# A cap of two loads under way on SyncE, and two moves at the end of a recurrence

### What is the reference?

```python
def _attn_ref(r, k, v, w, a, b):
    ...
    for t in range(S):
        ...
        y[:, :, t] = np.einsum('bhd,bhde->bhe', rt, state)
        Sa = np.einsum('bhde,bhe->bhd', state, at)
        state_decay = state * wt[:, :, None, :] - np.einsum('bhd,bhe->bhde', Sa, bt)
        state = state_decay + np.einsum('bhd,bhe->bhde', vt, kt)
    return y

def _moe_ref(x, w_in, conv_w, w_out):
    h = np.maximum(x @ w_in, 0.0)
    ...
    gate = 1.0 / (1.0 + np.exp(-conv_out))      # conv_out: 3 taps along the tokens
    return (h * gate @ w_out)

def _moe2_ref(x, w_ch1, w_ch2):
    X = np.fft.fft(np.fft.fft(x, axis=1), axis=2)
    u = x + np.real(X)
    ...
    ch = np.maximum(un @ w_ch1, 0.0) @ w_ch2     # un: u with mean 0 and variance 1 in each row
    return u + ch
```

### Which lines change?

`load` now issues every load of the steps. Before it issues one, SyncE waits until the load before the last one has landed. In LAST the job `rows:0:0:1` stands ahead of the last three `y` jobs. The small Sigmoid activation moves from the start of the channel part to the job `late` of the recurrence.

```diff
-st:0:1:1 xt:0:0:1 st:0:1:3 y:0:1:1 y:0:1:2 y:0:1:3 rows:0:0:1
+st:0:1:1 xt:0:0:1 st:0:1:3 rows:0:0:1 y:0:1:1 y:0:1:2 y:0:1:3
 ...
     @block.sync
     def _(sp):
+        sent = {}
+        on_way = []
+
+        def load(done, to, data):
+
+            if len(on_way) >= 2:
+                sp.wait_ge(*on_way[-2])
+            sent[done.name] = sent.get(done.name, 0) + 16
+            on_way.append((done, sent[done.name]))
+            sp.dma_start(to, data).then_inc(done, 16)
+
 ...
-            sp.dma_start(rt[:, c, :, :, :].rearrange("p n k t -> p (n k t)"), dram["rt"][g, c]).then_inc(s_rt[c], 16)
-            sp.dma_start(zt[:, c, :, 0:C], dram["vt"][g, c].rearrange("p (n t) -> p n t", t=C)).then_inc(s_vt[c], 16)
+            load(s_rt[c], rt[:, c, :, :, :].rearrange("p n k t -> p (n k t)"), dram["rt"][g, c])
+            load(s_vt[c], zt[:, c, :, 0:C], dram["vt"][g, c].rearrange("p (n t) -> p n t", t=C))
 ...
-                sp.dma_start(w_in[:, cols], dram["w"][g, :, cols]).then_inc(s_w[b], 16)
+                load(s_w[b], w_in[:, cols], dram["w"][g, :, cols])
 ...
```

```diff
+            if stage == "late":
+                nc.scalar.activation(inv_d[0:1, 0, 0:1], ident[0:1, 0:1], ACT.Sigmoid)
 ...
-        nc.scalar.activation(sg[0:1, 0:1], ident[0:1, 0:1], ACT.Sigmoid)
```

More of the change, by code:

```diff
@@ L323, in load_a @@
                     fill_of(sp, ("akv", g - 1, 0, NB - 1))
-            sp.dma_start(at[:, :, :].rearrange("p n t -> p (n t)"), dram["a"][g]).then_inc(s_a, 16)
+            load(s_a, at[:, :, :].rearrange("p n t -> p (n t)"), dram["a"][g])
         def load_kb(g, b):
@@ L332, in load_kb @@
             n = PAIRS // NB * 4 * C
-            sp.dma_start(kb[:, 4 * b:4 * b + 4, :, :, :].rearrange("p n c k t -> p (n c k t)"),
-                         dram["kb"][g, :, n * b:n * b + n]).then_inc(s_kb[b], 16)
+            load(s_kb[b], kb[:, 4 * b:4 * b + 4, :, :, :].rearrange("p n c k t -> p (n c k t)"),
+                         dram["kb"][g, :, n * b:n * b + n])
         def load_v(g):
@@ L338, in load_v @@
                 fill_of(sp, ("akv", g - 1, 0, NB - 1))
-            sp.dma_start(v_tok[:, :, :].rearrange("p h d -> p (h d)"), dram["v"][g]).then_inc(s_v, 16)
+            load(s_v, v_tok[:, :, :].rearrange("p h d -> p (h d)"), dram["v"][g])
         def load_rows(half):
```

### What does the profiler show before the change?

How to read it: one execution, slowest core, us unless ns; L and a number is a source line. 1 busy time by engine, 2 the same in 40 slices (tenths; PEclk the granted TensorE clock), 3 DMA queues, 4 the chain that set the end, 5 groups by cost and what they waited for, 6 DMA issues and landing times.

```text
span 902.5 us, 26307 instructions
## 1 busy us (share of the span) xinstructions
PE 828.8 (92%) x11117; PEld 794.5 (88%) x11117; DVE 611.4 (68%) x1219; ACT 409.5 (45%) x785; POOL 169.0 (19%) x170
## 2 busy tenths in 40 slices
PE   1789879979989989999898999999999999999998
PEld 1679779879888888988798899999999999999998
DVE  7987877977877887643586648656487554875522
ACT  2566346345338337453464347523475244752311
POOL 2260570471371380331000000000000000000000
PEclk9779998998899898999999999999999999999999
DMA  9851664664673672447950100002000020000000
GB/s 309 245 191 50 235 207 145 217 219 143 209 236 131 213 246 63 107 137 241 348 226 1 46 9 23 1 2 75 1 23 1 1 75 20 4 1 1 23 23 23
DMA packets 58677, 100.79 MB, mean 112 GB/s; under 512 B 28529, under 2 KB 40562, under 8 KB 54898
## 3 DMA queue, kind: packets, MB, share of 16 engines
q1 hardware_dynamic: 58052, 98.86, 33.2%
q10 hardware_dynamic: 510, 0.25, 0.1%
HBM read 76.40 MB, written 22.70 MB: 110 GB/s over the span
## 4 chain that ended last, share of the span: by engine, by line
PE 42%; DVE 7%; ACT 1%; issue 1%; DVEq 0%; ACTq 0%
PE inv L1439 20%; PE psum L1501 10%; PE psum L1467 8%; PE psum L1521 2%; DVE stats L1308 1%; PE psum L1537 1%; DVE hid L1254 1%; DVE res L1299 1%; DVE tok L1310 1%; DVE xn L1243 1%; DVE res L1300 1%; DVE moments L1309 0%; PE psum L1430 0%; DVE cross L1294 0%; DVE cross L1293 0%
## 5 line engine op out<-in xcount | busy, mean ns | idle before, releaser
L1439 PE MATMUL inv<-xn,w 128*128 128x384 f32 x640 | 124.7, 338 | 0.2 <-DVE xn L1243 0.2
L1439 PEld LDWEIGHTS inv<-xn,w 128*128 128x128 f32 x640 | 110.6, 188 | 0.5 <-DVE xn L1243 0.5
L1439 PE MATMUL inv<-xs,w 128*128 128x384 f32 x504 | 93.7, 339 | 3.6 <-PEq L1655 2.3
L1439 PEld LDWEIGHTS inv<-xs,w 128*128 128x128 f32 x504 | 88.7, 191 | 4.2 <-issue 4.2
L1467 PE MATMUL psum<-w,gs 128*128 128x320 f32 x576 | 88.9, 310 | 0.1
L762 PE MATMUL bank<-at,kb 64*64 64x64 f32 x1536 | 55.1, 243 | 35.3 <-DMA xi<-in_xi 19.3
L1467 PEld LDWEIGHTS psum<-w,gs 128*128 128x128 f32 x576 | 86.2, 188 | 0.7 <-DVE gs L1249 0.7
L762 PEld LDWEIGHTS bank<-at,kb 64*64 64x64 f32 x1536 | 49.6, 153 | 39.8 <-DMA xi<-in_xi 19.3
L564 DVE TENSOR_TENSOR inv<-inv,outer 128x31 f32<-128x31 f32 (+15 forms) x186 | 64.9, 349 | 6.4
L562 DVE TENSOR_TENSOR outer<-low,inv 128x31 f32<-128x31 f32 (+15 forms) x186 | 62.5, 336 | 5.2
L1501 PE MATMUL psum<-w,hid 128*128 128x320 f32 x360 | 59.9, 311 | 2.3 <-DVE res L1318 1.3
(11 more groups left out here) (135 smaller groups left out, 1634.8 us busy)
## 6 DMA issues: line engine op xcount, KB each, us to landing
kb<-in_kb SPq DMA_DIRECT2D x24, 512.0 KB, 7.0
rt<-in_rt SPq DMA_DIRECT2D x12, 1024.0 KB, 7.0
w_in<-in_tables SPq DMA_DIRECT2D x13, 499.0 KB, 3.7
high_scratch<-w_in SPq DMA_DIRECT2D x13, 499.0 KB, 4.5
low_scratch<-w_in SPq DMA_DIRECT2D x13, 499.0 KB, 3.8
at<-in_a SPq DMA_DIRECT2D x6, 1024.0 KB, 5.4
zt<-in_vt SPq DMA_DIRECT2D x12, 512.0 KB, 8.9
w_in<-in_w SPq DMA_DIRECT2D x18, 260.0 KB, 4.0
```

The lines of the kernel that those rows point to most:

```text
L1439: last = mm(ps[bank][:, 0:HALF], a[:, 128 * f:128 * f + 128], y[:, HALF * half:HALF * (half + 1)], start=(i == 0), stop=(i == len(every) - 1))
```

### How long did it take before?

| what | value |
|---|---|
| median of three runs | 911.54 us (910.42 to 913.17) |
| profiled execution, its own time | 904.38 us |
| span of the profile | 902.5 us |
| granted TensorE clock, mean of the span | 0.958 |
| TensorE matmul busy | 828.8 us (92%) |
| VectorE busy | 611.4 us (68%) |
| ScalarE busy | 409.5 us (45%) |
| GpSimd busy | 169.0 us (19%) |
| DMA over the span | 100.79 MB, mean 112 GB/s |

### What was expected?

The prediction took TensorE's idle time at the seam and the start as what changes, with TensorE nearly always busy after the seam: 911.5 - 2.0 + 1.8, about 911.3 us, range 907.5 to 915.0.

### Did it help?

Run time went up by 1.2%.

The change makes the kernel slower. The median of 20 runs is 916.04 us, against 907.89 us for 20 runs of the kernel before; the ratio is 1.0115, with a 95% interval of 1.0092 to 1.0139, or about 10.4 us of 908. (The 911.54 us ahead of the prediction was the median of the first three of these runs.)

The account below looks back on a forecast made before the run.

Parts of the forecast that it names:

- I put that at about 1.8 us: At the start, SyncE waits out delays between small loads of w and kb before xi; about 1.8 us lost.
- carried on, as forecast: The start's loss of about 1.8 us was to persist, with VectorE nearly fully busy behind it.
- Taking xi for what gates the start: At the start, TensorE and ScalarE were said to begin when xi has landed, at 19.29 us before the change.
- I take the cap as free there: In the later steps, loads are issued singly behind other waits, so the cap was to cost nothing.
- The way to a slower end that the prediction named: The cap also delays w and kb in each step, about 0.8 us in five steps, making 915.3 us.
- the gain of 2.0 us: At the seam between blocks, earlier cast and subtract end TensorE's 2.29 us idle wait; about 2.0 us off the path.
- the table load: A load of 1.28 us beside TensorE's own matmuls of half 1; moving it was worth about nothing more.

### Why was the prediction wrong?

The prediction was 911.3 us and no clear difference, from 2.0 us gained at the seam between the blocks, 1.8 us lost at the start, and nothing lost in the steps between. Measured is 1.15% slower, about 10.4 us.

**The main cause is the cap at the start of the kernel.** There the transfers are the limit. With all inputs queued the DMA engines moved 296 GB/s in the first 20 us; with two loads under way they moved 223. TensorE's first matmul came 5.25 us later, and so did VectorE's first solve. With the cap at the start alone (and the moves at the seam kept) the kernel was 0.83% slower than before (0.40 to 1.25), 7.5 us; with the cap everywhere but at the start 0.34% (-0.09 to 0.77), 3.1 us; the mean of the first is 5.3 us (1.4 to 9.2) above that of the second. The depth of the cap sets how late the start is: with one, two and four loads under way and with no cap (moves kept) the first 20 us ran at 135, 223, 289 and 306 GB/s, and the first solve began at 50.5, 38.0, 33.3 and 32.1 us.

**The step that failed: "I put that at about 1.8 us", the price of the start.** The place and the mechanism were right: delays waited out between small loads ahead of xi, an input that TensorE and ScalarE need to begin, and then a late w for the next step. The loss was also carried on, as forecast. The size was wrong: 5.25 us at the first solve, 5.99 at the second (70.11 us against 64.12), and 7.5 us (3.6 to 11.3) in the time with the cap at the start alone. The prediction put a price on a few delays. It should have asked whether two loads keep the DMA engines full, and the first scan gave the answer: VectorE could begin on the first 260 KB load 2.74 us after its issue. Two of them per 2.74 us are about 194 GB/s, an estimate from that row, and the page of before showed 309 GB/s in its first slice. The Trainium skill, "DMA: Bandwidth & Descriptors", section "Anatomy of one DMA — SWDGE (gpsimd) path", states for DMAs issued by GpSimd a fixed part of about 2.0 us, mostly completion, and bytes over 436 GB/s on top. By that page, as an estimate, a load of 260 KB takes 2.6 us, two in turn run at about 204 GB/s and one at about 102. The 2.74 us here, for a load issued by SyncE, are near that; the runs measured 223 and 135 GB/s, over a mix of sizes up to 1 MB and with some transfers outside the cap.

**Taking xi for what gates the start was too narrow.** The prediction had TensorE and ScalarE begin when xi has landed. With xi issued ahead of kb (the inputs that are scaled before TensorE's first matmuls), it landed 9 us sooner, and the first solve began only 1.8 us sooner and the second at the same time as in the changed kernel. The kernel took 916.84 us, with no gain to be seen: kb, w and then the next step's a were late in its stead. In the changed kernel some 2.0 MB were missing by 40 us.

**"I take the cap as free there", in the later steps, failed as well.** The reason given was that loads are issued singly there. They are not: SyncE issues three loads of kb right behind each other, in 2.87 us in the kernel before and in 6.09 with the cap. GpSimd's waits for kb were 9.6 to 10.6 us without a cap in the steps or with four loads, 19.7 to 21.4 with two, and 68.5 with one, where TensorE then waited 80.6 us for GpSimd and the kernel took 999.71 us. With two loads the cost is 3.1 us by the run with the cap in the steps alone, with an interval that includes zero. The way to a slower end that the prediction named was this one, at 4.0 us; the larger share came from the start instead.

**At the seam the wait was read rightly, but the gain of 2.0 us is not seen in the time.** The prediction took 2.0 us off by issuing the cast and subtract ahead of the last outputs, and had TensorE nearly always busy from there on. TensorE's idle time at the meeting of the engines did fall, from 2.29 to 0.64 us, and the table load hid in ScalarE's idle time as forecast. But TensorE's next wait, for ScalarE's activation, grew from 1.31 to about 2.2 us, and in the kernel after the granted clock was 0.60 behind it. From the last matmuls of the recurrence to the end of the third group of the first projection it is 16.29 us in the kernel after, against 17.06 before: 0.8 us gained. With both moves and no cap the stretch up to the third group was 2.1 us shorter: 1.43 us at the meeting, and 0.66 net behind it, where 24 matmuls took 4.40 us in place of 5.98 and the next wait grew. The time with the moves alone was 0.9999 of before (0.9955 to 1.0042), so the 2.0 us are neither shown nor excluded.

What stays open: how the 10.4 us divide between start and steps to the microsecond. That the start has the larger share rests on the times of the runs, and no one trace shows it. The kernel after was 9.6 us behind before at its third solve (136 us of before's time) and 3.0 behind at its fifth (276 us), while the granted clocks differed both ways: 0.76 against 0.88 from 40 to 110 us of either trace, 0.94 against 0.87 from 190 to 270. The trace with the cap everywhere but at the start began its first solve 1.0 us ahead of before, and still came to the last matmuls of the recurrence 7.1 us behind it (the kernel after 7.4).

### What carries over to other kernels?

In this kernel a cap on loads under way was a cap on the rate, of about the bytes under way over one load's time from issue to landing: 194 GB/s by that estimate for two loads, 223 measured. Work that quotient out from the trace before setting a cap, and leave the start, where every engine waits for its inputs, uncapped or deep (here four loads were enough: 289 GB/s, and 0.26% over before, -0.23 to 0.75). When many loads together are late, as here, bringing one forward only changes which one is waited for.

### What did the runs show of the hardware?

The gain at the seam can be taken back by TensorE's clock. In the kernel after, a stretch in which TensorE was idle for more than half the time is followed by one at a mean granted clock of 0.60, near the lower of its two levels, with TensorE full of work; the stretches of the timeline:

```profile
448.00:452.00 4.00, 1.76 (x10) 1.47 (x9) 2.77 (x4) 2.15 (x4) 0.00 (x0) 0.98 0.98 395
452.00:456.00 4.00, 4.00 (x16) 4.00 (x16) 2.91 (x3) 1.80 (x4) 0.00 (x0) 0.60 1.03 417
```

The 32 matmuls there took 7.36 us. With the moves alone, after an idle stretch of the same length (2.23 us), the clock stayed at 1.00 and the same 32 took 5.82 us. Of the seven traces with both moves, four show these 32 matmuls at 7.36 to 7.38 us and three at 5.79 to 5.82. In the kernel before they took 5.79, but there the clock was low a group earlier, behind the 2.29 us of idle time at the meeting of the engines, and 24 matmuls took 5.98 us in place of 4.40:

```profile
440.00:444.00 4.00, 4.00 (x17) 4.00 (x16) 1.31 (x2) 1.94 (x4) 0.00 (x0) 0.63 0.97 353
```

The same code at this place thus differs by 1.5 us between runs, and why the clock fell in one and not in the other the traces do not show. The Trainium skill, "TensorE: Matmul & The Clock Gate", Part 1, states that the number of matmuls run at the low clock at a kernel's start varies from run to run of one kernel. These traces show a like variation in mid-kernel, between kernels that are the same at this place.
